# Attention start-up: scale folded into exp, two pairs per VectorE operation, and partner exchange by TensorE

## The edit

The factor 1/8 moves from q (a GpSimd operation per visit) into the exp's `scale`, and the negated maxima are scaled where they are joined. In the four early phases, VectorE's reductions and products take both pairs in one operation each (three operations in place of six and of GpSimd's twelve), the partner's maxima and sums come through a matmul with a permuted identity (`swap`, the one for maxima times 1/8), and the product with the inverse moves from GpSimd to VectorE. The fifth phase starts one tick later, the first split of w by ScalarE moves one tick later, and some orders within a tick change.

```diff
+        swap = [place(f"swap{i}", [P, P], F32, YT_AT + 8192 + 512 * i) for i in range(2)]
-            SC.append(a if k < 0 else M0 - 3 + (4 * k if k < 8 else 32 + (k - 8) * 121 // 35))
+            SC.append(a if k < 0 else M0 - 2 if k == 0 else M0 - 3 + (4 * k if k < 8 else 32 + (k - 8) * 121 // 35))
-        scale_at = {SC[FIRST_OF[w - 1]]: w for w in range(N_QK, len(VISITS))}
-        split_w_at = {M0 + 2 * f - 5: f for f in range(FF)}
+        split_w_at = {M0 + 2 * f - 5 if f else M0 - 4: f for f in range(FF)}
+            if kind == "scores" and where in [(2, 0), (3, 0)]:
+                return s_inv, INVERTED(where[0]) - 1
             # TensorE
             def scores(a):
-                        pe.wait_ge(s_scaled, w + 1)
+                        pe.wait_ge(s_qk[w % N_QK], QK_IN[w])
+            def exchange_maxima(a):
+                if a == 0:
+                    pe.wait_ge(s_swap, 4)
+                pe.wait_ge(s_own, ALL_OWN(a))
+                pe.matmul(XMAX(a), swap[1][:], own[:, a % 2, :, :].rearrange("p h n -> p (h n)"),
+                          start=True, stop=True, skip_group_check=True).then_inc(s_xmax, 1)
+            def exchange_sums(a):
+                pe.wait_ge(s_exp, ALL_EXPED(a))
+                pe.matmul(XSUM(a), swap[0][:], rsum[:, a % 2, :, :].rearrange("p h n -> p (h n)"),
+                          start=True, stop=True, skip_group_check=True).then_inc(s_xsum, 1)
             # TensorE's ticks
                     scores(scores_at[t])
+                    if early(scores_at[t]):
+                        exchange_maxima(scores_at[t])
+                if t == PRO_PHASES:
+                    times_v(pv_at[t])
+                if t in sums_at and early(sums_at[t]):
+                    exchange_sums(sums_at[t])
-                if t in pv_at:
+                if t in pv_at and t != PRO_PHASES:
             # ScalarE
-                                   bias=shift[:, a % 2, hd, n:n + 1], scale=1.0,
+                                   bias=shift[:, a % 2, hd, n:n + 1], scale=SCALE,
             # VectorE, maxima
+                if early(a):
+                    for n in range(BOTH):
+                        dve.tensor_reduce(blocks_of(own, s)[:, :, :, n], both(bank[:, b0:b0 + 2, :], n), AX.X,
+                                          ALU.max, negate=True).then_inc(s_own, 1)
+                    dve.wait_ge(s_xmax, a + 1)
...
+                    dve.scalar_tensor_tensor(out=shift[:, s, :, :], in0=own[:, s, :, :], scalar=SCALE,
+                                             in1=XMAX(a).rearrange("p (h n) -> p h n", h=2), op0=ALU.mult,
+                                             op1=ALU.min).then_inc(s_shift, 1)
+                    return
             # VectorE, sums
+                if early(a):
+                    dve.wait_ge(s_xsum, a + 1)
...
+                    dve.scalar_tensor_tensor(out=inv[:, s, :, :], in0=rsum[:, s, :, :], scalar=1e-9,
+                                             in1=XSUM(a).rearrange("p (h n) -> p h n", h=2), op0=ALU.add,
+                                             op1=ALU.add).then_inc(s_inv, 1)
+                    dve.wait_ge(s_inv, INVERTED(a) - 1)
+                    dve.reciprocal(inv[:, s, :, :], inv[:, s, :, :]).then_inc(s_inv, 1)
+                    dve.wait_ge(s_inv, INVERTED(a))
+                    for n in range(BOTH):
+                        v_ = both(prob_of(a)[:, :, :], n)
+                        by = blocks_of(inv, s)[:, :, :, n].unsqueeze(3).to_broadcast([P, 2, 2, keys_of(n)])
+                        dve.tensor_tensor(v_, v_, by, ALU.mult).then_inc(s_norm, 1)
+                    return
             # VectorE's ticks
+                if t == PRO_PHASES - 1:
+                    turn(turn_at[t])
                 if t in sums_at:
                     sums(sums_at[t])
-                if t in turn_at:
+                if t in turn_at and t != PRO_PHASES - 1:
                     turn(turn_at[t])
             # GpSimd's ticks
-            for w in range(N_QK):
-                scale_q(w)
             for t in range(TICKS):
-                if t in scale_at:
-                    scale_q(scale_at[t])
-                if t in sums_at:
+                if t in sums_at and not early(sums_at[t]):
                     normalise(sums_at[t])
```

More of the change, by code:

```diff
@@ L300, in build @@
         s_qk = [sem(f"s_qk{i}") for i in range(N_QK)]
-        s_scaled = sem("s_scaled")
+        s_swap, s_xmax, s_xsum = sem("s_swap"), sem("s_xmax"), sem("s_xsum")
         s_v = [sem(f"s_v{i}") for i in range(N_V)]
@@ L330, in build @@
         SCORED = lambda a: a + 1
-        OWN = MOVED = {a: sum(NB[:a + 1]) for a in range(PHASES)}
-        OTHER = lambda a: 4 * (a + 1)
+        MOVED = {a: sum(NB[:a + 1]) for a in range(PHASES)}
+        BOTH = 3
+        assert all(bs == (0, 1, 2) for parts in PHASE[:PRO_PHASES] for _, _, _, bs in parts)
+        OWN = counted((a, n) for a in range(PHASES) for n in range(BOTH if early(a) else NB[a]))
+        ALL_OWN = lambda a: OWN[a, (BOTH if early(a) else NB[a]) - 1]
+        OTHER = lambda a: 4 * (a + 1 - PRO_PHASES)
         SHIFTED = lambda a: a + 1
-        EXPED = NORMED = counted((a, hd, n) for a, hd in sorted(k for ks in exps_at.values() for k in ks)
+        EXPED = counted((a, hd, n) for a, hd in sorted(k for ks in exps_at.values() for k in ks)
                                  for n in range(NB[a]))
-        ALL_EXPED = ALL_NORMED = lambda a, hd=1: EXPED[a, hd, NB[a] - 1]
+        ALL_EXPED = lambda a, hd=1: EXPED[a, hd, NB[a] - 1]
+        NORMED = counted((a, n) for a in range(PHASES) for n in range(BOTH if early(a) else 2 * NB[a]))
+        ALL_NORMED = lambda a: NORMED[a, (BOTH if early(a) else 2 * NB[a]) - 1]
+        XMAX = lambda a: bank[:, bank_of["scores", a, 0], 448:448 + 2 * MAX_NB]
+        XSUM = lambda a: bank[:, bank_of["pv", a] if a < 2 else bank_of["scores", a, 0], 480:480 + 2 * MAX_NB]
         INVERTED = lambda a: 2 * a + 2
@@ L340, in build, with both, blocks_of @@
         units_of = lambda a: [unit_of(p, bs[0]) for _, _, p, bs in PHASE[a]]
+        def both(a, b):
+            c0, w = ITEMS[0][b][2], ITEMS[0][BOTH][2]
+            return a[:, :, 0:2 * w].rearrange("p h (m n) -> p h m n", m=2)[:, :, :, c0:c0 + keys_of(b)]
+        def blocks_of(a, s):
+            return a[:, s, :, :].rearrange("p h (m b) -> p h m b", b=BOTH)
         LAST_PHASE = [max(a for a in range(PHASES) if u in units_of(a)) for u in range(UNITS)]
@@ L971, in maxima @@
                 dve.wait_ge(s_scores, SCORED(a))
+                if early(a):
[3 more added lines that the diff above has]
+                    dve.wait_ge(s_xmax, a + 1)
+                    if a >= 2:
+                        dve.wait_ge(s_exp, ALL_EXPED(a - 2))
+                    dve.scalar_tensor_tensor(out=shift[:, s, :, :], in0=own[:, s, :, :], scalar=SCALE,
+                                             in1=XMAX(a).rearrange("p (h n) -> p h n", h=2), op0=ALU.mult,
+                                             op1=ALU.min).then_inc(s_shift, 1)
+                    return
                 for n, (m, b, c0) in enumerate(ITEMS[a]):
@@ L974, in maxima @@
                                       ALU.max, negate=True).then_inc(s_own, 1)
-                dve.wait_ge(s_own, OWN[a])
+                dve.wait_ge(s_own, ALL_OWN(a))
                 for g in range(4):
                     src = own[32 * (g ^ 1):32 * (g ^ 1) + 32, s, :, 0:nb]
-                    dve.tensor_tensor(other[32 * g:32 * g + 32, s, :, 0:nb], src, src, ALU.min).then_inc(s_other, 1)
+                    dve.tensor_scalar(other[32 * g:32 * g + 32, s, :, 0:nb], src, SCALE, None,
+                                      ALU.mult).then_inc(s_other, 1)
                 dve.wait_ge(s_other, OTHER(a))
@@ L981, in maxima @@
                     dve.wait_ge(s_exp, ALL_EXPED(a - 2))
-                dve.tensor_tensor(shift[:, s, :, 0:nb], own[:, s, :, 0:nb], other[:, s, :, 0:nb],
-                                  ALU.min).then_inc(s_shift, 1)
+                dve.scalar_tensor_tensor(out=shift[:, s, :, 0:nb], in0=own[:, s, :, 0:nb], scalar=SCALE,
+                                         in1=other[:, s, :, 0:nb], op0=ALU.mult, op1=ALU.min).then_inc(s_shift, 1)
             def sums(a):
                 s, nb = a % 2, NB[a]
+                if early(a):
+                    dve.wait_ge(s_xsum, a + 1)
+                    if a >= 2:
+                        dve.wait_ge(s_norm, ALL_NORMED(a - 2))
+                    dve.scalar_tensor_tensor(out=inv[:, s, :, :], in0=rsum[:, s, :, :], scalar=1e-9,
[9 more added lines that the diff above has]
+                    return
                 dve.wait_ge(s_exp, ALL_EXPED(a))
@@ L1106, in dve_program @@
             dve.memset(quarter, 0.25).then_inc(s_zero, 1)
+            dve.wait_ge(s_diag, DIAG_IDENT)
+            groups = lambda a: a[:].rearrange("p (g a n) -> p g a n", a=2, n=32)
+            for a in range(2):
```

(3 more changed lines are left out.)

## What the kernel has to compute

```python
# attention: q, k, v are (4, 8, 576, 64), float32; blocks of 64 are causal
scores = (1 / np.sqrt(64)) * (q @ k.transpose(0, 1, 3, 2))
scores = np.where(block_i >= block_j, scores, -1e9)
attn = np.exp(scores - scores.max(-1, keepdims=True))
attn = attn / (attn.sum(-1, keepdims=True) + 1e-09)
x = (attn @ v) as (2304, 512)
# MLP, d_ff = 2048
h = x @ w_in
g = np.where(h >= 1, h, np.where(h <= -1, 0, (h + 1) ** 2 / 4))
x = g @ w_out
# soft mixture: logits = x @ phi, softmax over tokens, 8 experts of 4 slots each
# (relu between w1 and w2), softmax over slots, back to (2304, 512)
```

## Where the time went without the edit

| | |
|---|---|
| median of 3 runs | 661.3 us (660.74 to 662.12) |
| the profiled execution | 663.3 us, span 662.0 us, mean granted clock 0.991 |
| PE, DVE, ACT, POOL busy | 606.5, 438.8, 275.7, 170.7 us |
| PE busy from 80 to 120, 120 to 200, 200 to 400, 400 to 662 us | 37.29, 78.38, 197.47, 244.84 us |
| first MLP matmul starts | 39.97 us after the start of the span |

### Profiler output for the unedited kernel

How to read it: one execution, slowest core, us unless ns; L and a number is a source line. 1 busy time by engine, 2 the same in 40 slices (tenths; PEclk the granted TensorE clock), 3 DMA queues, 4 the chain that set the end, 5 groups by cost and what they waited for, 6 DMA issues and landing times.

```text
span 662.0 us, 20178 instructions
## 1 busy us (share of the span) xinstructions
PE 606.5 (92%) x8173; PEld 488.5 (74%) x8173; DVE 438.8 (66%) x1288; ACT 275.7 (42%) x913; POOL 170.7 (26%) x385
## 2 busy tenths in 40 slices
PE   2477889999999999999999999999999999999973
PEld 2366778788888888787878878788888988984321
DVE  4848788878778887777676867777785444334223
ACT  5646645454544455333435433353442332230102
POOL 2676351633322333132121313212231000000000
PEclk9999989999999999999999999999999999998998
DMA  8774357695344692346562274642442799686958
GB/s 265 221 230 145 114 172 249 223 329 164 127 160 135 213 276 81 105 128 186 184 228 62 91 220 129 212 164 62 118 148 71 289 429 404 255 325 240 369 225 286
DMA packets 41196, 132.97 MB, mean 201 GB/s; under 512 B 5392, under 2 KB 11536, under 8 KB 39440
## 3 DMA queue, kind: packets, MB, share of 16 engines
q1 hardware_dynamic: 40352, 130.37, 57.6%
q10 hardware_dynamic: 752, 1.31, 0.6%
HBM read 118.55 MB, written 13.11 MB: 199 GB/s over the span
## 4 chain that ended last, share of the span: by engine, by line
PE 83%; DVE 5%; issue 3%; DMA 3%; POOL 2%; ACT 2%; SPq 1%; ACTq 0%; DVEq 0%
PE banks L666 11%; PE banks L644 11%; PE banks L646 10%; PE banks L645 10%; PE banks L667 10%; PE banks L668 10%; PE banks L620 8%; PE banks L600 7%; DMA w_sb<-w 2%; PE banks L737 2%; DVE own L973 1%; POOL prob L1211 1%; PE banks L683 1%; PE banks L724 1%; PE banks L694 1%
## 5 line engine op out<-in xcount | busy, mean ns | idle before, releaser
L1211 POOL TENSOR_SCALAR prob<-prob,inv 128x224 f32<-128x224 f32 (+8 forms) x264 | 128.4, 505 | 319.1 <-DVE inv L998 319.1
L644 PE MATMUL banks<-x_hi,w_hi 128*128 128x384 f32 x384 | 135.4, 353 | 2.9 <-POOL w_lo L1218 1.4
L646 PE MATMUL banks<-x_hi,w_lo 128*128 128x384 f32 x384 | 130.0, 339 | 0.0
L645 PE MATMUL banks<-x_lo,w_hi 128*128 128x384 f32 x384 | 129.6, 338 | 0.1
L1023 DVE SCALAR_TENSOR_TENSOR g_full<-g_a 128x384 f32<-128x384 f32 x96 | 55.6, 579 | 96.4 <-ACT g_a L886 96.1
L666 PE MATMUL banks<-w_hi,g_hi 128*128 128x512 f32 x288 | 117.8, 409 | 0.3 <-DVE y_tok L1048 0.2
L864 ACT ACTIVATE prob<-banks,shift 128x224 f32<-128x224 f32 (+8 forms) x264 | 102.0, 404 | 37.4 <-DVE shift L982 33.5
L886 ACT ACTIVATE g_a<-banks,small 128x384 f32<-128x384 f32 x96 | 55.8, 581 | 140.8 <-PE banks L646 140.8
L668 PE MATMUL banks<-w_hi,g_lo 128*128 128x512 f32 x288 | 114.2, 396 | 0.0
L667 PE MATMUL banks<-w_lo,g_hi 128*128 128x512 f32 x288 | 114.1, 396 | 0.0
L620 PEld LDWEIGHTS banks<-prob_t,v_sb 64*64 64x64 f32 x3328 | 60.0, 139 | 37.2 <-issue 37.1
(11 more groups left out here) (103 smaller groups left out, 615.1 us busy)
## 6 DMA issues: line engine op xcount, KB each, us to landing
w_lo<-w_scr SPq DMA_DIRECT2D x40, 512.0 KB, 3.3
w_hi<-w_scr SPq DMA_DIRECT2D x40, 512.0 KB, 4.8
w_sb<-w SPq DMA_DIRECT2D x7, 2048.0 KB, 12.3
qk_sb<-qk SPq DMA_DIRECT2D x32, 384.0 KB, 5.2
w_sb<-w SPq DMA_DIRECT2D x21, 512.0 KB, 9.1
v_sb<-v SPq DMA_DIRECT2D x48, 192.0 KB, 4.1
v_sb<-v SPq DMA_DIRECT2D x32, 288.0 KB, 4.4
w_raw<-w_mlp SPq DMA_DIRECT2D x16, 512.0 KB, 5.4
```

The source lines that it names most:

```text
L644: pe.matmul(o, wh, xh, start=(c == 0), stop=False)
L645: pe.matmul(o, wh, xl, start=False, stop=False)
L646: mm = pe.matmul(o, wl, xh, start=False, stop=(c == DC - 1))
L1211: pool.tensor_scalar(v_, v_, inv[:, s, hd, n:n + 1], 1.0, ALU.mult, ALU.mult).then_inc(s_norm, 1)
```

## A guess before measuring

The prediction took the fourth phase's chain to set the first 40 us and TensorE to bound the rest. Terms of 0.5 + 1.4 + 1.3 us, about 3.2 us earlier, led to 657.8 us, range 654.8 to 660.6.

## Measured

Slower: a run takes 0.92% more time than it did.

The changed kernel takes 666.76 us (median of 9 runs, 664.22 to 671.35) where the kernel before takes 660.9 us (9 runs beside it, 659.85 to 662.32): ratio 1.0092, 95% interval 1.0063 to 1.0121. It is slower by about 0.9%, and its runs spread over 7 us where those of before spread over 2.5 us. The profiled execution took 666.3 us, its span 665.0 us; that of the kernel before took 663.3 us, so the two traces differ by 3.0 us and show about half of the 5.9 us between the medians.

What follows compares the result with a forecast made beforehand.

Steps and rivals of the forecast that it cites:

- A microsecond taken from the start should reach the end.: After the MLP's first matmul at 39.97 us: TensorE is 94 to 99% busy, so time saved earlier shortens the whole run.
- The 0.3 us hoped for from GpSimd's being free earlier: Later phases, at the products with V, with stalls of 10.3 us: freeing GpSimd early may give 0.3 us.
- 0.5 us for the scaling: Ahead of the first scores: removing GpSimd's scaling of q saves 0.51 us.
- 1.3 us for earlier exponentials: Third and fourth phases: exponentials start 1.3 us earlier, since VectorE is handed back sooner.
- 1.4 us for the stretch on VectorE: From the end of the first split to the fourth turn: 5.7 us instead of 7.1 us, 1.4 us saved.
- The maxima of the fifth phase only change places with the sums.: VectorE's row in the start: the fifth phase's maxima with their exchange, 2.2 us, swap order with the fourth phase's sums.
- counter-scenario (663 us): VectorE becomes the start's limit, hand-overs cost twice, later phases add stalls: about 663 us; chance of slower 0.08.
- The exchange by matmul costs about what the copies cost: Partner exchanges: a matmul and two hand-overs between engines about equal the copies' 0.8 us per exchange.

## Review

### Why the prediction was wrong

The forecast was 657.8 us, faster; the kernel is slower, 666.8 us. The main cause of the loss is the one line that starts the fifth phase of attention a tick later (a tick is one place in the list that every engine walks). With that line alone put back the changed kernel takes 661.6 us (ratio to before 1.0003, 0.9976 to 1.0031, where the whole change has 1.0092, 1.0063 to 1.0121); with that line alone put into the kernel before, that one takes 671.5 us instead of 662.3 us. By which way the line costs is shown only in part. In the changed kernel it puts the second head's exponentials of that phase on ScalarE behind the first gate (the MLP's activation, which waits for a whole MLP step); TensorE needs their bank for the next scores and waits 2.53 or 2.54 us after the first MLP step. With only these exponentials moved ahead of the gate the time was 662.9 us (ratio 1.0024, 0.9993 to 1.0056), so their order matters. But in the one trace of that run the products with V at 128 us came no earlier (128.88 against 128.39 us), so the wait itself is not what is lost up to there. In the kernel before the same line cost in part by another way: VectorE's copies of the fifth phase's maxima between partner groups of partitions then stood beside GpSimd's split of the weights and took 6.72 us instead of 0.74 us.

Point by point:

- "A microsecond taken from the start should reach the end." This step failed, and it decided the sign. I had read TensorE's busy share of wide stretches, 94 to 99%, as its being the limit right from the MLP's start. The stretches began at 80 us, and the first and the last of them are at 93%; between the MLP's start and 80 us TensorE was 82% busy (kernel before; columns: busy us and instructions of PE, PEld, DVE, ACT, POOL, then the granted clock, the DMA share and GB/s):

```profile
40.00:60.00 20.00, 17.11 (x299) 15.04 (x300) 12.31 (x45) 10.30 (x37) 12.68 (x26) 1.00 0.59 185
60.00:80.00 20.00, 15.85 (x255) 13.63 (x253) 17.06 (x55) 12.60 (x58) 10.54 (x24) 1.00 0.43 151
```

  From the products of the sixth phase (66 us) to those at 128 us the kernel before and the changed one take 61.42 us each, though the clock fell at different places in them, and with the gap behind the first MLP step filled with matmuls and the clock kept up the sixth phase's products came at 66.96 instead of 66.97 us. So by these marks TensorE does not set the pace there. That it is the row of VectorE, 82 to 88% busy from 60 to 120 us, is what I take from its load; no run tests that alone. A head start of 1.69 us had become a lag of 0.56 us by the first of those marks, and the lag stayed. The 0.3 us hoped for from GpSimd's being free earlier did not come either, with the same 61.42 us.
- The three terms of the head start, 0.5 us for the scaling, 1.3 us for earlier exponentials, 1.4 us for the stretch on VectorE from the first split of x to the fourth phase's turn (its transposes), summed to 3.2 us; measured were 1.69 us. The first two were right: that split ended at 26.41 us instead of 28.36 us, 1.95 us earlier against 1.8 us forecast. The stretch behind it gave nothing: 7.08 us after, 7.03 us before. I had priced VectorE's operations by rows in which nothing ran against them. GpSimd, freed of its products, now splits the weights from 26.78 to 32.95 us, in just this stretch, and beside it VectorE's three products took 2.16 us instead of 1.09 us and the four partner copies of the fifth phase 1.52 us instead of 0.8 us. The forecast also left out the load of V: the fourth phase's products began only when it had landed, at 35.11 us, 0.35 us after the turn. If it lands then whatever VectorE does, no more than about 1.8 us of head start could have shown (an estimate: 36.88 us, where these products began before, less 35.11 us).
- "The maxima of the fifth phase only change places with the sums." True on VectorE, and I stopped there. I did not follow the delayed phase to the next engine: its exponentials go to ticks 6 and 7, tick 7 begins with the gate, and the gate waits for a whole MLP step. I had the delay in my counter-scenario (663 us) at 8%, with VectorE as its cause, not ScalarE's order.
- "The exchange by matmul costs about what the copies cost" held: from the end of the first phase's maxima (7.69 us) to its shift (8.44 us) there are 0.75 us, against 0.8 us for the copies.

How the loss reaches the end stays open for the larger part. By 128 us the trace has 0.56 us of it, a second trace of the same kernel 0.34 us. The rest, 3.0 us in the first and 5.7 us in the second, lies between 128 us and the logits of the first unit: a stall of TensorE of 1.77 or 3.29 us at 143 to 144 us, before the same instruction, that ends on no event in the trace, with a fall of the clock behind it. The kernel with the exponentials moved, in which TensorE's list is the same, has it too in the one execution traced (3.33 us, in 668.43 us where the median is 662.87). Where TensorE's list was shifted or reordered it was not at that instruction: with 96 instructions more at the start stalls of 2.46 and 1.07 us came at 443 and 510 us, with the gap filled one of 1.13 us at 411 us, and with the delay taken back none in its trace, though two of its ten executions took 666.5 and 667.0 us. A shift of 24 instructions in the kernel before cost 1.8 us (0.05 to 0.52%), with a stall of 1.09 us at 142 us. But the second trace of the changed kernel has one of 1.47 us at 351 us that the first has not, so one execution is no measure of them. Since the line put back also reorders TensorE's list, it is not shown whether its 5 us come from the waits of the delayed phase or from where the stalls then fall. Nor does the change gain without the delay: the MLP then starts at 40.22 us, where it was 39.97 us, and the kernel is neither faster nor slower than before.

### What to carry to other kernels

When an in-order schedule moves a piece of work by one slot, follow it through every engine's list to the slot where it now stands, and look at what stands just ahead of it there: here a gate that waits for a whole MLP step, and look at what runs beside it, here GpSimd's split of the weights. A head start is worth something only if the stage behind it is paced by the engine that starts earlier; two marks at either end of that stage, compared between kernels, tell. When stalls that no wait explains come and go between executions, say of each trace where its execution lies in the spread of all. And price an operation that is moved to another engine beside what the freed engine will then be doing.

### What the runs showed of the hardware

VectorE's product of two SBUF operands can take twice as long beside a GpSimd subtraction of two SBUF operands. One line's operations in the changed kernel: least, median and greatest ns, first and last start in us.

```profile
L1053 DVE TENSOR_TENSOR prob<-prob,inv x6: 292/418/551, 13.5 to 18.0; 128x128 f32<-128x128 f32 x2, 128x256 f32<-128x256 f32 x2, 128x384 f32<-128x384 f32 x2
L1053 DVE TENSOR_TENSOR prob_early<-prob_early,inv x6: 291/484/1074, 23.1 to 27.9; 128x128 f32<-128x128 f32 x2, 128x256 f32<-128x256 f32 x2, 128x384 f32<-128x384 f32 x2
```

The largest, of 384 elements, takes 551 ns with GpSimd idle and 1074 ns with its split running. The Trainium skill says, in "GPSIMD Engine Reference", section "1. Specifications", that GpSimd shares its SBUF interfaces with VectorE, with contention where a VectorE instruction has two SBUF inputs; the trace agrees. In the kernel before with the delay alone a single partner copy, 32x12 with two SBUF operands, took 6.07 us, where the median of 24 is 166 ns. It ended when GpSimd's operations, its split of the weights and one scaling of q from 33.09 to 39.06 us, were over:

```profile
L978 DVE TENSOR_TENSOR other<-own x24: 158/166/6071, 8.4 to 55.1; 32x12 f32<-32x12 f32 x24
```

VectorE's transposes of one operand, 1.26 us at 28.86 us beside the same split, were not slowed against 1.27 us at 21.53 us with GpSimd idle.

TensorE can stop for 1 to 3 us with no wait that the trace names. In the traces of kernels with shifted instructions the place was another, and two executions of one kernel differed too (a stall at 351 us in one of them). One row of the page after, columns: packets, MB, share of 16 engines.

```profile
q8 instruction: 65, 1.06, 0.6%
```

That is 16.3 KB a packet. The Trainium skill says, in "Advanced Engine Details and Errata", section "ISA Cache", that an instruction cache line is 16 KB, 256 instructions; the size agrees with the row. That the stalls are waits for such a line is not shown by any run here.
